# Splitting each stage's first inputs inside the stage before it, with the recurrence's bonus product in pieces and its state sum on TensorE

### What does this kernel compute?

```python
# recurrence; H=8 heads, D=48
for t in range(S):
    cur = np.einsum('bhd,bhe->bhde', u[None] * kt, vt)
    y[:, :, t] = np.einsum('bhd,bhde->bhe', rt, state + cur)
    state = wt[:, :, :, None] * state + np.einsum('bhd,bhe->bhde', kt, vt)
...
# hidden layer; x of 384, w_in 384x1024, w_out 1024x384
h = np.maximum(x @ w_in, 0.0)
for k in range(K):
    conv_out += conv_w[k][None, None, :] * hp[:, k:k + S, :]
gate = 1.0 / (1.0 + np.exp(-conv_out))
return (h * gate @ w_out).astype(np.float32)
...
# attention; each expert e of 4, heads of 64
q = x @ wq[e]; k = x @ wk[e]; v = x @ wv[e]
scores = scale * (q @ k.transpose(0, 2, 1))
scores = np.where(causal, -1000000000.0, scores)
a = np.exp(scores - scores.max(-1, keepdims=True))
a /= a.sum(-1, keepdims=True) + 1e-09
ye = a @ v @ wo[e]
out += mask[..., None] * w[:, :, kk:kk + 1] * ye
```

### What was edited?

Hidden layer: its weights are split inside the recurrence (high parts on ScalarE from step 12, low parts on VectorE in the last steps), its convolution constants are turned there by TensorE, and batch 0 of its input is loaded and split there. Attention: constants are made by GpSimd in the hidden layer, the weights and batch 0 are loaded and split in the hidden layer's last batch. A raw buffer is shared by both sets of weights, `w_f` and `rk` lie where the hidden layer's input comes later, and the waits for the last stores move into the following stage. Recurrence: GpSimd makes `r*k` in three pieces, each released by a state or a mask, the turns of `k` and `r` go to VectorE (`decay`), and the old state is added by a TensorE matmul with the identity, so that `acc` goes.

```diff
+class HiddenInputs:
...
+    def split_w_hi(self, nc, act, n):
+        act.wait_ge(*((self.s_in, 16) if n < self.FT else (self.s_out, 16)))
+        cols = slice(self.FF * n, self.FF * (n + 1))
+        nc.scalar.activation(self.w_hi[:, cols], self.raw[:, cols], ACT.Copy).then_inc(self.w_split_hi, 1)
+    def split_w_lo(self, nc, dve, n):
+        dve.wait_ge(self.w_split_hi, n + 1)
+        cols = slice(self.FF * n, self.FF * (n + 1))
+        nc.vector.tensor_tensor(self.w_lo[:, cols], self.raw[:, cols], self.w_hi[:, cols].bitcast(F32),
+                                ALU.subtract).then_inc(self.w_split, 1)
+    def first_x_hi(self, nc, act, t):
+        act.wait_ge(self.s_x[t], 16)
+        nc.scalar.activation(self.x_hi[:, t], self.x_t[:, t], ACT.Copy).then_inc(self.x_hi_ready, 2)
+    def first_x_lo(self, nc, dve, t):
+        dve.wait_ge(self.x_hi_ready, 2 * t + 2)
...
 def recurrence(nc, w_img, kr_img, v_img, u_img, x_dram, following):
...
                 if hb == 3:
-                    load_next(sp)
+                    following.load(sp)
+                if hb == NB - 1:
+                    sp.wait_ge(r_turned, NB)
+                    sp.wait_ge(bont_psum, NB)
+                    for n in range(2):
+                        sp.wait_ge(x_stored[n], 32 * (NB // 2 - 1))
+                    following.load_x(sp, x_dram, 0)
...
             store(NB - 1)
-            for n in range(2):
-                sp.wait_ge(x_stored[n], 16 * NB)
...
             for hb in range(1, NB):
-                pool.wait_ge(scanned, 2 * hb + 2)
...
                 if hb >= 2:
                     pool.wait_ge(bont_psum, hb - 1)
-                G.tensor_tensor(rk[:, s2], r_f, k_f, ALU.mult).then_inc(rk_ready, 1)
-                pool.wait_ge(rk_ready, hb + 1)
-                pool.wait_ge(ld_w[s2], 16 + 32 * (hb // 2))
-                k2, r2, w2 = pairs(k_f), pairs(r_f), pairs(w_f[:, s2])
-                G.tensor_tensor(k2[:, :, 0], k2[:, :, 0], w2[:, :, 1], ALU.mult).then_inc(k_turned, 1)
-                G.tensor_tensor(r2[:, :, 1], r2[:, :, 1], w2[:, :, 0], ALU.mult).then_inc(r_turned, 1)
+                for n in range(CH):
+                    i = CH * hb - 2 * CH + 1 + n
+                    if hb == 1:
+                        pool.wait_ge(scanned, 4)
+                    elif hands_on(i):
+                        pool.wait_ge(st_ready, step(i) + 1)
+                    else:
+                        pool.wait_ge(a_ready, 2 * i + 3)
+                    cols = slice(NP * P * n, NP * P * (n + 1))
+                    G.tensor_tensor(out[:, cols], r_f[:, cols], k_f[:, cols], ALU.mult).then_inc(rk_ready, 1)
...
                     take_bonus_t((i + 3) // CH)
+                if 0 <= i - FIRST_HI < 2 * FT:
+                    following.split_w_hi(nc, act, i - FIRST_HI)
+                if i == N - 4:
+                    following.first_x_hi(nc, act, 0)
+                if i == N - 3:
+                    following.first_x_hi(nc, act, 1)
+                    following.first_x_hi(nc, act, 2)
...
+                if hb >= 1:
+                    k2, r2, w2 = pairs(kr[:, s3, 0]), pairs(kr[:, s3, 1]), pairs(w_f[:, hb % 2])
+                    dve.wait_ge(rk_ready, rk_pieces(hb))
+                    V.tensor_tensor(k2[:, :, 0], k2[:, :, 0], w2[:, :, 1], ALU.mult).then_inc(k_turned, 1)
+                    V.tensor_tensor(r2[:, :, 1], r2[:, :, 1], w2[:, :, 0], ALU.mult).then_inc(r_turned, 1)
...
                 kv = bank[7][:, 0:NP * D].rearrange("p (n d) -> p n d", d=D)
-                if c > 0:
-                    dve.wait_ge(st_ready, step(i))
-                    V.tensor_tensor(acc[:], kv, st[:, i % 2], ALU.add).then_inc(acc_ready, 1)
-                else:
-                    V.tensor_copy(acc[:], kv).then_inc(acc_ready, 1)
+                if i == CONV_AT:
+                    V.tensor_copy(following.conv_sb[:], bank[7][:, NP * D:NP * D + 3 * NF]).then_inc(following.conv_ready, 1)
                 if i >= 1:
                     dve.wait_ge(y_psum, i)
-                dve.wait_ge(acc_ready, step(i) + 1)
-                V.tensor_tensor(st[:, (i + 1) % 2], acc[:], g_p[:, :, c:c + 1].broadcast_to([P, NP, D]),
+                V.tensor_tensor(st[:, (i + 1) % 2], kv, g_p[:, :, c:c + 1].broadcast_to([P, NP, D]),
                                 ALU.mult).then_inc(st_ready, 1)
...
+                for n in {N - 4: (0, 1), N - 3: (2,), N - 1: (3, 4)}.get(i, ()):
+                    following.split_w_lo(nc, dve, n)
+                for t in {N - 3: (0,), N - 2: (1, 2)}.get(i, ()):
+                    following.first_x_lo(nc, dve, t)
...
                 if j >= 1:
-                    pe.wait_ge(acc_ready, j)
+                    pe.wait_ge(st_ready, j)
+                if i == CONV_AT:
+                    pe.wait_ge(following.s_conv, 16)
+                    nc.tensor.transpose(bank[7][:, NP * D:NP * D + 3 * NF], following.conv_rows[:, :], ident[0:3 * NF, 0:3 * NF])
...
+                if i % C > 0:
+                    m = mm(bank[7][:, 0:NP * D], ident[:], st[:, i % 2].rearrange("p n d -> p (n d)"), start=False, stop=True,
+                           skip_group_check=True)
                 m.then_inc(kv_psum, 1)
...
 def hidden(nc, x_dram, inputs, z_dram, following):
...
+            for n in range(2):
+                sp.wait_ge(inputs.x_stored[n], 32 * B)
...
+            sp.wait_ge(z_stored, 16 * (B - 1))
+            following.load_z(sp, z_dram, 0)
             store(B - 1)
-            sp.wait_ge(z_stored, 16 * B)
...
+                    if last and f in (0, 1, 2):
+                        following.split_w_hi(nc, act, f)
+                    if last and f in (3, 4, 5):
+                        following.split_z_hi(nc, act, 0, f - 3)
...
+                    if last and f in (1, 2, 3):
+                        following.split_w_lo(nc, dve, f - 1)
+                    if last and f in (4, 5, 6):
+                        following.split_z_lo(nc, dve, 0, f - 4)
+            inputs.split_w_lo(nc, dve, 2 * FT - 1)
...
-            pe.wait_ge(c_zero, 3)
-            pe.wait_ge(weights.s_conv, 16)
-            nc.tensor.transpose(bank[7][:, 0:3 * NF], weights.conv_rows[:, :], ident[0:3 * NF, 0:3 * NF]).then_inc(c_conv, 1)
-            pe.wait_ge(c_convs, 1)
-            pe.wait_ge(w_split, 1)
             make_h(0, 0)
             make_h(0, 1)
-            pe.wait_ge(w_split, 2)
+            pe.wait_ge(w_split, 2 * FT)
...
 def attention(nc, z_dram, inputs, out):
...
-            pe.wait_ge(c_ready, 4)
-            pe.wait_ge(w_split, 1)
```

More of the change, by code:

```diff
@@ L90, in __init__ @@
         F, FF = w_in.shape
[L91 to L94, removed]
+        FT, NF = F // P, FF // P
+        self.FT, self.FF, self.S = FT, FF, n_tokens
+        self.N_IN = FT * FF
+        self.raw = raw
+        self.raw_in = self.raw[:, 0:self.N_IN].rearrange("p (t n) -> p t n", t=FT)
+        self.raw_out = self.raw[:, self.N_IN:].rearrange("p (t n) -> p t n", t=NF)
+        self.conv_rows = scope.sb("conv_rows", [conv_w.shape[0] * NF, P])
+        self.conv_sb = scope.sb("conv_sb", [P, conv_w.shape[0] * NF])
+        self.w_hi = scope.sb("w_hi", [P, 2 * self.N_IN], F32R)
+        self.w_lo = scope.sb("w_lo", [P, 2 * self.N_IN], F32R)
+        self.x_place, self.x_bytes = nc.sbuf_base, 3 * FT * n_tokens * 4
+        self.x_t = scope.sb("x_t", [P, FT, n_tokens])
+        self.x_hi = scope.sb("x_hi", [P, FT, n_tokens], F32R)
+        self.x_lo = scope.sb("x_lo", [P, FT, n_tokens], F32R)
         self.s_in, self.s_conv, self.s_out = scope.sem("s_in"), scope.sem("s_conv"), scope.sem("s_out")
+        self.s_x = [scope.sem(f"s_x{t}") for t in range(FT)]
+        self.w_split_hi, self.w_split = scope.sem("w_split_hi"), scope.sem("w_split")
+        self.x_hi_ready, self.x_split, self.conv_ready = scope.sem("x_hi_ready"), scope.sem("x_split"), scope.sem("conv_ready")
+        self.x_stored = [scope.sem(f"x_stored{n}") for n in range(2)]
     def load(self, sp):
@@ L101, in load, with load_x, __init__ @@
         sp.dma_start(self.raw_out, w_out.rearrange("(t p) n -> p t n", p=P)).then_inc(self.s_out, 16)
-class AttentionWeights:
-    def __init__(self, nc, ctx, w_gate, wq, wk, wv, wo):
+    def load_x(self, sp, x_dram, b):
+        for t in range(self.FT):
+            sp.dma_start(self.x_t[:, t, :], x_dram[one(b), P * t:P * (t + 1), :].rearrange("b p s -> p (b s)")
+                         ).then_inc(self.s_x[t], 16)
+    def split_w_hi(self, nc, act, n):
[12 more added lines that the diff above has]
+        dve.wait_ge(self.x_hi_ready, 2 * t + 2)
+        nc.vector.tensor_tensor(self.x_lo[:, t], self.x_t[:, t], self.x_hi[:, t].bitcast(F32),
+                                ALU.subtract).then_inc(self.x_split, 2)
+class AttentionInputs:
+    def __init__(self, nc, ctx, raw, S, w_gate, wq, wk, wv, wo):
         self.args = w_gate, wq, wk, wv, wo
-        scope = Scope(nc, ctx, "attw")
+        scope = Scope(nc, ctx, "attw", "right")
```

(91 more changed lines are left out.)

139 lines of the change are left out of this document (61 added, 78 removed).

### What does the profiler show before the change?

One profiled execution on the slowest core, in us unless ns is written; L12 is line 12 of the kernel. 1 busy time (PEld: TensorE's weight loads), 2 busy tenths in 40 slices (PEclk: granted clock), 3 DMA queues, 4 the chain that ended last, 5 costly groups with the idle time before them and its releaser, 6 DMA issues. The chain is left out here.

```text
span 702.8 us, 11887 instructions
## 1 busy us (share of the span) xinstructions
PE 605.4 (86%) x4601; PEld 526.4 (75%) x4601; DVE 439.6 (63%) x747; ACT 359.6 (51%) x820; POOL 149.2 (21%) x154
## 2 busy tenths in 40 slices
PE   1987989895689999999999629789898988999887
PEld 0766868684689999999999529578777766777765
DVE  6899999972656755765766332625563655374663
ACT  2646564734645665665665333634463445343441
POOL 1444444311000000000000030532252226222331
PEclk9988695958789999999999959989999999999999
DMA  9449498703700030030010041000200020000001
GB/s 343 151 71 199 115 300 197 183 3 84 209 1 0 1 136 1 0 134 0 1 68 1 0 159 46 0 1 1 102 27 9 1 102 35 1 12 23 35 1 67
DMA packets 22263, 49.55 MB, mean 71 GB/s; under 512 B 6924, under 2 KB 14500, under 8 KB 21348
## 3 DMA queue, kind: packets, MB, share of 16 engines
q1 hardware_dynamic: 22212, 48.85, 23.8%
HBM read 34.69 MB, written 14.16 MB: 70 GB/s over the span
## 5 line engine op out<-in xcount | busy, mean ns | idle before, releaser
L1075 POOL TENSOR_SCALAR att_a<-att_a,att_rden,att_gate 128x128 f32<-128x128 f32 (+5 forms) x96 | 68.0, 720 | 184.7 <-DVE att_rden L1249 184.7
L1132 ACT ACTIVATE att_a<-att_ps,att_nmax 128x128 f32<-128x128 f32 (+5 forms) x96 | 60.0, 630 | 74.1 <-DVE att_nmax L1242 58.1
L73 PE MATMUL hid_ps<-hid_g_lo,hid_w_hi 128*128 128x384 f32 x192 | 67.7, 353 | 7.8 <-DVE hid_g_lo L806 7.8
L73 PE MATMUL hid_ps<-hid_x_lo,hid_w_hi 128*128 128x384 f32 x192 | 66.4, 346 | 6.2 <-ACT hid_conv_sb L769 5.4
L74 PE MATMUL hid_ps<-hid_g_hi,hid_w_lo 128*128 128x384 f32 x192 | 66.5, 346 | 0.0
L75 PE MATMUL hid_ps<-hid_g_hi,hid_w_hi 128*128 128x384 f32 x192 | 66.5, 346 | 0.0
L796 DVE SCALAR_TENSOR_TENSOR hid_cv<-hid_h,hid_conv_sb,hid_cv 128x768 f32<-128x768 f32 x64 | 64.9, 1015 | 2.1 <-ACT hid_cv L729 0.9
L75 PE MATMUL hid_ps<-hid_x_hi,hid_w_hi 128*128 128x384 f32 x192 | 65.7, 342 | 0.0
L74 PE MATMUL hid_ps<-hid_x_hi,hid_w_lo 128*128 128x384 f32 x192 | 65.6, 342 | 0.0
L1242 DVE TENSOR_REDUCE att_nmax<-att_ps 128x1 f32<-128x128 f32 (+5 forms) x96 | 55.2, 617 | 7.4 <-PE att_ps L1354 6.1
L350 ACT ACTIVATE rec_a_t<-rec_ident,rec_bon 128x128 f32<-128x128 f32 x192 | 58.6, 390 | 0.7
(11 more groups left out here) (148 smaller groups left out, 1451.6 us busy)
## 6 DMA issues: line engine op xcount, KB each, us to landing
rec_kr<-in_kr_img SPq DMA_DIRECT2D x10, 576.0 KB, 10.1
rec_kr<-in_kr_img SPq DMA_DIRECT2D x3, 1536.0 KB, 9.2
rec_v_n<-in_v_img SPq DMA_DIRECT2D x8, 576.0 KB, 11.1
x_features<-rec_x_p SPq DMA_DIRECT2D x16, 288.0 KB, 11.0
hid_x_t<-x_features SPq DMA_DIRECT2D x12, 384.0 KB, 5.2
z_features<-hid_z_t SPq DMA_DIRECT2D x4, 1152.0 KB, 4.9
att_z_t<-z_features SPq DMA_DIRECT2D x12, 384.0 KB, 3.9
out_y<-att_o_sb SPq DMA_DIRECT2D x24, 192.0 KB, 1.9
```

The lines of the kernel that those rows point to most:

```text
L73: nc.tensor.matmul(dst, xh, yl, start=start, stop=False, skip_group_check=True)
L1075: G.tensor_scalar(probs, probs, rden[:, t % STEPS, e:e + 1], gate[:, b % 2, 2 * ep + e, i:i + 1], ALU.mult, ALU.mult).then_inc(a_scaled, 1)
L1132: A.activation(a[:, t % NA, e, 0:n], ps[:, start:start + n], ACT.Exp, bias=nmax[:, t % STEPS, e:e + 1], accum_out=den[:, t % STEPS, e:e + ...
```

### How fast was the old version?

| | before |
| --- | --- |
| median of three runs | 702.74 us |
| profiled execution, own time | 704.82 us |
| its span | 702.8 us |
| mean granted TensorE clock | 0.915 |
| busy: TensorE, VectorE, ScalarE, GpSimd | 605.4, 439.6, 359.6, 149.2 us |

### What did the forecast say?

The prediction took VectorE to pace the recurrence, with TensorE close behind. From 702.7 us it took 15 us for the recurrence and 22 us for the two borders, giving about 666 us, range 646 to 688 us.

### Did it help?

Faster: a run takes 5.8% less time than it did.

The changed kernel takes 662.24 us, the median of four runs (658.87 to 665.35), against 702.77 us before: a ratio of 0.9416, with a 95% interval of 0.9385 to 0.9447, or 40.5 us less. The profiled execution is the fastest of the four (658.87 us, span 657.0 us), so its own difference from the profile of before is larger, 45.8 us.

| profiled execution, us | before | after | saved |
| --- | --- | --- | --- |
| last group of the recurrence starts | 167.35 | 154.63 | 12.7 |
| from its end (1.08 later) to the hidden layer's first matmul | 13.0 | 1.9 | 11.1 |
| hidden layer, first to last matmul | 220.8 | 215.0 | 5.8 |
| from there to the attention's first matmul | 13.6 | 2.4 | 11.2 |
| attention, first matmul to the end | 287.0 | 282.0 | 5.0 |

The account below looks back on a forecast made before the run.

Parts of the forecast that it names:

- The gaps at the borders: TensorE's waits for identity, constants, weights and split batch at both stage borders go, saving 11 us and 11 us.
- The recurrence: VectorE's steps: 4 us saved in each of seven half batches, 26 us in all, counted as 15 us for TensorE.
- The first step: Recurrence: VectorE sets the pace, and GpSimd's products hold its SBUF-reading operations, some 4.5 us in a half batch.
- the two savings: Recurrence, each half batch: 4.5 us of GpSimd's holds removed, against 1.9 us of added turns, plus 1.1 us for the sum.
- TensorE "close behind": Recurrence: TensorE, busy 35.70 of 40 us at clock 0.79, gets a state sum too and needs a better clock.
- The way to a slower kernel: Pieces miss the masks, turns add 13 us, state sums some 8 us, late weights hold ScalarE: near 708 us; slower 0.05.
- The high end of the range: Whole kernel at 688 us, if TensorE's clock stays and the recurrence gains nothing.

### Why was the prediction right, and where a step was wrong?

The main cause of the 40.5 us is the two borders: with the recurrence's own steps as before and only the early splits, constants, loads and moved store waits, the kernel took 671.57 us, 31.8 us less than before, and 9 us came on top from the recurrence's steps (662.24 us).

- **The gaps at the borders, forecast at 11 and 11 us.** Right in size, and in mechanism for two thirds of it: the gaps in TensorE's work between the stages fell by 11.1 and 11.2 us in the profiles, from 13.0 (one transposition of 0.3 us in it) to 1.9 and from 13.6 to 2.4 us. The forecast took all of it for constants and splits. Putting back only the two waits for the last stores made the gaps 5.8 and 6.3 us and the kernel 672.80 us, so about 7.7 of the 22.3 us were the stores' landing, which had kept a finished block from ending.
- **What the forecast left out: the stages behind the gaps.** The hidden layer became 5.8 us and the attention 5.0 us shorter. It came in every profile: in all seven kernels with the early splits the hidden layer took 215.0 to 217.1 us and the attention 281.2 to 284.7 us, against 220.8 and 287.0 us in the one profile of before. For the attention it is read in its first stretch, about the same matmuls (windows: length, busy PE, PEld, DVE, ACT, POOL, then the granted clock; the kernel before, then the changed one):

```profile
415.80:434.00 18.20, 17.23 (x92) 15.93 (x92) 5.68 (x5) 5.50 (x11) 3.44 (x2) 0.76 0.19 66
```

```profile
375.00:388.40 13.40, 13.31 (x94) 12.95 (x94) 2.23 (x4) 3.96 (x10) 0.00 (x0) 1.00 0.50 178
```

  The granted clock was 0.76 behind an idle gap of 13.6 us and 1.00 behind one of 2.4 us, and 18.2 us at 0.76 is 13.8 us at 1.00: nearly all of the 4.8 us is the clock. That the shorter gap alone brings the clock is not shown: behind the same 2.4 us the first 13.4 us of the attention were granted 1.00 in three of the kernels and 0.87 or 0.88 in three others; behind 6.3 us, with the store waits put back, it was 0.79, and behind the 13.6 us of before 0.68. In the hidden layer 2.0 us lie between the first matmul and the first use of `hid_g_lo` (15.0 us before, 13.0 us after); the other 3.8 us were not traced.
- **The recurrence, forecast at 15 us of a possible 26 us.** The term was too large: 9.3 us between the medians (671.57 to 662.24), 9.7 us between the recurrences of those two profiles. The first step, that VectorE set the pace and was held by GpSimd, is shown: its held operations fell from means of 1370, 1598 and 1630 ns to 348, 251 and 160 ns.

  The Trainium skill says the same in "SBUF — State Buffer", section "Who interferes with whom": a VectorE instruction with two SBUF inputs contends with a GpSimd instruction that reads SBUF, and one with at most one SBUF input, outside some modes, does not. The trace agrees: with GpSimd's work as before and only the state sum on TensorE, the state product, which then reads PSUM, took 343 ns in place of 1370, while products of two SBUF operands still took 1165 and 2132 ns on average.

- **The step that failed is that the two savings add up**, 4.5 us for GpSimd's holds (less 1.9 us for the turns) and 1.1 us for the sum in each half batch, some 18 and 8 us in all. From the 671.57 us of the borders alone, the state sum on TensorE alone led to 656.30 us, GpSimd's part alone to 661.24 us, both to 662.24 us. The sum was worth more than its 8 us, most likely because it also freed the state product (343 ns in place of 1370); VectorE stayed full with it (116.5 of the 120 us from 20 to 140 us). GpSimd's part on top brought VectorE to 105.4 us, but the freed time became waiting: in those 120 us it idles 8.9 us for TensorE ahead of the masked writes of the scores, against 2.3 us before and 5.0 us with the sum alone, and 5.8 us ahead of state products. The two turns take 1.7 us of the step in which VectorE applies the decay and does not wait.

  Making that step shorter did not help either. With two operations of 0.55 us moved out of it and nothing else changed, it fell from 7.64 to 6.70 us, but from the 11th step's masked write to the last step's both kernels took 70.0 us. That kernel's recurrence did end 4.8 us earlier in its profile, but 3.1 us of this lie in two steps that ran at a granted clock of 1.00 in place of 0.84, and in all it took 659.70 us, which is not separated from 662.24 us. In that last stretch every kernel with the state sum, GpSimd's part or both took 68.9 to 70.1 us, against 74.0 us with neither and 77.0 us before. What holds them all there was not isolated.
- **TensorE "close behind", needing a better clock**, for which the forecast took 11 of the 26 us off. Right in kind after the change, where VectorE waits for TensorE, and too small. As a reading of the kernel before it was wrong: TensorE looked close because it was busy 35.70 of 40 us, but at a low clock (0.79). With the same code in the recurrence it was busy 17.35 of 20 us at 0.59 and 15.18 of 20 us at 0.91, and the masked writes started at the same times within 0.1 us. After the change the clock did rise in places (0.94 from 100 to 140 us, but 0.74 from 60 to 80 us), and the recurrence still did not get its 26 us.
- **The way to a slower kernel.** It did not come: the splits on ScalarE and VectorE left the steps where they were (masked writes within 0.1 us of those before, with the splits in). Late data did cost TensorE some waits in the changed kernel's trace, 3.1 us for the convolution's rows and 3.1 us for pieces of GpSimd's product (2.0 us for the whole product before).

The sum was forecast at 37 us and came to 40.5 us: the recurrence fell short by about 6 us, and the stages behind the borders gave some 10 us that had not been counted. So part of the nearness of 666 to 662.24 us is luck, two misses that offset. The high end of the range, 688 us, is also 7 us above what its own condition gives, a recurrence that gains nothing (702.7 - 22).

Open is whether GpSimd's part, on top of the state sum, costs something: the medians differ by 5.9 us (656.30 and 662.24) and the recurrences of the two profiles by 3.8 us in the same direction, but the intervals of the ratios overlap (0.9296 to 0.9421 and 0.9385 to 0.9447), and 3.1 us of the 3.8 lie in three steps at a granted clock of 1.00 against 0.74. Also open is what the pieces do by themselves: with the product whole and the turns left on VectorE the time was the same (661.82 us).

### What carries over to other kernels?

Between two stages, look at what TensorE waits for one by one, the wait for a last store that ends a block among it, and move each into the stage ahead where its engine is idle; the stage behind may then start at a higher clock as well, here 0.87 to 1.00 in place of 0.68 over the attention's first 13.4 us. Two cures for the same engine's load need not add, since the time that the second one frees can become waiting for another engine; and a step made shorter can come back in the steps next to it (3.3 us in four steps here), so compare whole stretches, at the same granted clock. A busy share of TensorE at a low granted clock says little about how close it is: here it was 87% at 0.59 and 76% at 0.91 with the same steps.

### What did the runs show of the hardware that was not expected?

An operand moved from SBUF to PSUM freed an operation from GpSimd without touching GpSimd: 1370 ns to 343 ns for 192 elements, with GpSimd's instructions the same. Part of the hold moved on to other operations of two SBUF operands (one went from 539 to 975 ns, another from 164 to 2132 ns). And the clock in a stage's first stretch is not a matter of the gap alone: behind a gap of 1.9 us the hidden layer's first matmul took 0.41 us in the changed kernel and 0.66 us in the kernel that had GpSimd's work as before and only the state sum on TensorE.
